# Attention's instruction order written out per head pair, and the short ends of q and k in one tile

## What was changed

The rolled loop is replaced, on each of the four engines, by a loop over head pairs in which the order of the nine units and of all other work is written out. Transposes of probabilities come three to four units behind their scores. The last 64 rows of q and of k land in one tile (`ends_in`), which takes one transpose instead of two and needs no zeros. Row maxima and thresholds have four places instead of two. GpSimd does both q splits between the thresholds of units 2 and 3.

In the diff, "..." stands for what is left out, for the most part the removed lines of the old loops.

```diff
@@ -102,8 +102,8 @@
         minus_tau = sb("minus_tau", [P, 1])
         q_scale = sb("q_scale", [P, 1])
-        neg_max = sb("neg_max", [P, 2])
-        thresh = sb("thresh", [P, 2])
+        neg_max = sb("neg_max", [P, 4])
+        thresh = sb("thresh", [P, 4])
         sums = sb("sums", [P, 2, UNITS])
         den = sb("den", [P, 2, UNITS])
@@ -168,10 +168,11 @@
-        (_, q_in, k_in, v_in, q_raw, k_raw, q_dup, k_hl, k_low, probs, pT_a, pT_b, oT_a, oT_b, back_w, raw_early, lg_parts) = at_once([
+        (_, q_in, k_in, ends_in, v_in, q_raw, k_raw, q_dup, k_hl, k_low, probs, pT_a, pT_b, oT_a, oT_b, back_w, raw_early, lg_parts) = at_once([
             ("first_slot", [P, 2 * SLOT], F32),
-            ("q_in", [P, KT, 2, D], F32),
-            ("k_in", [P, KT, 2, D], F32),
+            ("q_in", [P, JT, 2, D], F32),
+            ("k_in", [P, JT, 2, D], F32),
+            ("ends_in", [P, 2, D], F32),
             ("v_in", [P, 2, KT, 2 * D], F32),
             ("q_raw", [P, S], F32),
             ("k_raw", [P, KX], F32),
@@ -367,12 +368,7 @@
-        DELAY = 3
-        SPLITS_Q = {2: 0, 3: 1}
-        SPLITS_K = {4: 0, 5: 1}
-        PIECE_AT = (7, 8)
-        WEIGH_A = {7: (0, 1, 2), 8: (3, 4)}
@@ -429,19 +425,17 @@
         @block.sync
         def _(sp):
             def load_qk(p):
-                for src, dst, landed in ((q_pairs, q_in, q_landed[p % 2]), (k_pairs, k_in, k_landed[p % 2])):
+                for x, (src, dst, landed) in enumerate(((q_pairs, q_in, q_landed[p % 2]), (k_pairs, k_in, k_landed[p % 2]))):
                     for a in range(2):
-                        sp.dma_start(dst[:, 0:JT, a, :],
+                        sp.dma_start(dst[:, :, a, :],
                                      full_rows(src, p)[:, a, :].rearrange("p (j d) -> p j d", j=JT)
                                      ).then_inc(landed, 16)
-                    if p == 0:
-                        sp.wait_ge(tails_clear, 2)
-                    sp.dma_start(dst[0:HALF, JT, :, :], tail_rows(src, p)).then_inc(landed, 16)
+                    sp.dma_start(ends_in[x * HALF:(x + 1) * HALF, :, :], tail_rows(src, p)).then_inc(landed, 16)
             def load_v(p):
                 s = p % 2
                 if p < 2:
-                    sp.wait_ge(tails_clear, 3)
+                    sp.wait_ge(tails_clear, 1)
                 else:
                     sp.wait_ge(oT_psum, 2 * (p - 1))
                 for a in range(2):
@@ -546,8 +540,6 @@
         @block.gpsimd
         def _(pool):
-            pool.memset(q_in[:, JT, :, :], 0.0).then_inc(tails_clear, 1)
-            pool.memset(k_in[:, JT, :, :], 0.0).then_inc(tails_clear, 1)
@@ -613,7 +605,7 @@
                 pool.wait_ge(k_split, 2 * p + a + 1)
             def threshold(n):
-                b = n % 2
+                b = n % 4
                 pool.wait_ge(nmax_ready, n + 1)
@@ -675,28 +667,43 @@
             pool.tensor_scalar(x_sb[:, FULL:, TOKEN], x_sb[:, FULL:, TOKEN], tail_shift[:, 0:1], None, ALU.add
                                ).then_inc(token_numbers, 1)
             piece = 0
...
+            for p in range(PAIRS + 1):
+                n = UNITS * p
+                now, more = p < PAIRS, p + 1 < PAIRS
+                if p >= 1:
                     divisors(p - 1, JT, 2 * JT)
                     divisors(p - 1, 2 * JT, UNITS)
...
+                if now:
+                    threshold(n)
+                if p >= 1:
                     divide_tail(p - 1)
...
+                if not now:
+                    continue
+                threshold(n + 1)
+                threshold(n + 2)
+                if more:
+                    pool.wait_ge(thr_ready, n + 3)
+                    split_q(p + 1, 0)
+                    split_q(p + 1, 1)
+                threshold(n + 3)
+                threshold(n + 4)
+                if p >= 1 and piece < EARLY_PIECES:
+                    split_piece(piece)
+                    piece += 1
+                threshold(n + 5)
+                if more:
+                    pool.wait_ge(thr_ready, n + 6)
+                    split_k(p + 1, 0)
+                threshold(n + 6)
+                if more:
+                    pool.wait_ge(thr_ready, n + 7)
+                    split_k(p + 1, 1)
+                threshold(n + 7)
+                threshold(n + 8)
+                divisors(p, 0, JT)
+                if p >= 1 and piece < EARLY_PIECES:
+                    split_piece(piece)
+                    piece += 1
             for j in range(CHUNKS, EARLY):
                 if j == CHUNKS:
@@ -769,14 +776,11 @@
         @block.tensor
         def _(pe):
-            def turn_tails(p, cols):
-                if p >= 1:
-                    pe.wait_ge(q_landed[p % 2], 48 * (p // 2 + 1))
-                    pe.wait_ge(k_landed[p % 2], 48 * (p // 2 + 1))
-                for x, src in enumerate((q_in, k_in)):
-                    mm = pe.transpose(turn_bank[:, cols + x * P:cols + (x + 1) * P],
-                                      src[:, JT, :, :].rearrange("p a d -> p (a d)"), ident[:, :])
-                mm.then_inc(raw_trans, 1)
+            def turn_ends(p):
+                pe.wait_ge(q_landed[p % 2], 48 * (p // 2 + 1))
+                pe.wait_ge(k_landed[p % 2], 48 * (p // 2 + 1))
+                pe.transpose(turn_bank[:, P:2 * P], ends_in[:, :, :].rearrange("p a d -> p (a d)"), ident[:, :]
+                             ).then_inc(raw_trans, 1)
             def turn_raw(p, x, bank=out_and_back):
                 src, landed = (q_in, q_landed) if x == 0 else (k_in, k_landed)
@@ -855,44 +859,82 @@
                 mm.then_inc(x_psum, 1)
             pe.wait_ge(s_ident, 1)
...
             turn_raw(0, 0)
...
+            turn_ends(0)
             turn_raw(0, 1, ps[:, 4, :])
...
+            for p in range(PAIRS + 1):
+                n = UNITS * p
+                now, more, past = p < PAIRS, p + 1 < PAIRS, p >= 1
+                if now:
                     scores(n)
...
+                if past:
+                    turn(n - 3)
                     back(p - 1, 0)
...
+                if now:
+                    scores(n + 1)
+                if past:
+                    turn(n - 2)
+                if more:
+                    if past:
+                        pe.wait_ge(x_ready, backs_of(p - 1, 0) + 1)
+                    turn_raw(p + 1, 0)
+                if now:
+                    scores(n + 2)
+                if past:
+                    pe.wait_ge(pT_ready, tails_turned(n - 2) - 1)
+                if more:
+                    turn_ends(p + 1)
+                if past:
+                    turn_tail(n - 2)
+                if more:
+                    pe.wait_ge(raw_copied, 3 * (p + 1) + 1)
+                    turn_raw(p + 1, 1)
+                    pe.wait_ge(raw_copied, 3 * (p + 1) + 2)
+                if past:
+                    turn(n - 1)
+                if now:
+                    scores(n + 3)
+                if past:
+                    turn_tail(n - 1)
+                if now:
+                    scores(n + 4)
+                    turn(n)
+                if past:
+                    if more:
+                        pe.wait_ge(raw_copied, 3 * (p + 1) + 3)
+                    weigh(p - 1, 1, (0, 1))
+                if now:
+                    turn(n + 1)
+                if past:
+                    weigh(p - 1, 1, (2, 3, 4))
+                if now:
+                    turn_tail(n + 1)
+                if now:
+                    scores(n + 5)
+                    turn(n + 2)
+                    scores(n + 6)
+                    scores(n + 7)
+                    turn(n + 3)
+                if past:
                     back(p - 1, 1)
...
+                if now:
+                    turn_tail(n + 3)
+                if now:
+                    scores(n + 8)
+                    turn(n + 4)
+                    if p == 0:
                         pe.wait_ge(raw_copied, 3 * (p + 1) + 3)
...
+                    weigh(p, 0, (0, 1))
+                    turn(n + 5)
+                    weigh(p, 0, (2, 3, 4))
+                    turn_tail(n + 5)
             pe.wait_ge(s_const, 11)
...
@@ -1093,26 +1135,43 @@
             dve.wait_ge(s_tau_ready, 2)
             dve.wait_ge(act_loaded, 1)
...
+            for p in range(PAIRS + 1):
+                n = UNITS * p
+                now, past = p < PAIRS, p >= 1
+                if now:
                     row_max(n)
...
+                if past:
                     scale_rows(p - 1, 0)
...
+                if now:
+                    row_max(n + 1)
+                if past:
                     reciprocals(p - 1, 2 * JT, UNITS, 3)
...
+                if now:
+                    mask(n)
+                if past:
                     reciprocals(p - 1, JT, 2 * JT, 2)
...
+                if now:
+                    row_max(n + 2)
+                    mask(n + 1)
+                    row_max(n + 3)
+                    mask(n + 2)
```

(149 more changed lines are left out.)

## The program it belongs to

```python
scores = scale * np.matmul(q, k.transpose(0, 1, 3, 2))
thresh = np.max(scores, axis=-1, keepdims=True) - tau
scores = np.where(scores >= thresh, scores, -1000000000.0)
scores = scores - np.max(scores, axis=-1, keepdims=True)
attn = np.exp(scores)
attn = attn / (np.sum(attn, axis=-1, keepdims=True) + 1e-09)
attention_out = np.matmul(attn, v)
```

## Where the time went without the edit

| | |
|---|---|
| time, median of 3 | 1193.37 us (1191.22 to 1193.87) |
| the profiled execution | 1194.52 us, span 1192.5 us |
| busy in the span: TensorE matmul | 1066.7 us (89%) |
| VectorE, ScalarE, GpSimd | 680.8 (57%), 449.1 (38%), 779.4 us (65%) |
| chain that ended last: TensorE, ScalarE, VectorE | 77%, 8%, 6% of the span |

### Profiler output for the unedited kernel

The page is one execution under the profiler, slowest core; times in us unless marked ns, Lnnn a source line. Parts: engine busy times, 40 slices in busy tenths (PEclk is TensorE's granted clock), DMA queues, the critical chain, the costliest instruction groups (busy, mean ns, idle before and its releaser), DMA issues.

```text
span 1192.5 us, 19608 instructions
## 1 busy us (share of the span) xinstructions
PE 1066.7 (89%) x6444; PEld 875.4 (73%) x6445; DVE 680.8 (57%) x1240; ACT 449.1 (38%) x865; POOL 779.4 (65%) x733
## 2 busy tenths in 40 slices
PE   3888888888888527999999999989999999999997
PEld 3665666566655315888888888878998999999996
DVE  2666666666666561223223422597777778778774
ACT  2656565656565201212122221342333333333332
POOL 6666766655453176288869971286776777777765
PEclk9999999999999858999999999998999999999999
DMA  4533453353255226164546553100100100100000
GB/s 91 125 94 89 117 134 95 72 138 77 67 174 190 83 98 256 62 211 150 185 154 216 184 183 106 56 18 1 36 18 18 35 18 18 35 18 18 18 1 35
DMA packets 98295, 110.13 MB, mean 92 GB/s; under 512 B 62464, under 2 KB 62464, under 8 KB 97728
## 3 DMA queue, kind: packets, MB, share of 16 engines
q1 hardware_dynamic: 84320, 77.64, 22.7%
q10 hardware_dynamic: 10256, 19.46, 4.8%
q0 software_dynamic: 3664, 12.34, 2.8%
HBM read 67.42 MB, written 27.32 MB: 79 GB/s over the span
## 4 chain that ended last, share of the span: by engine, by line
PE 77%; ACT 8%; DVE 6%; issue 5%; POOL 2%; DMA 1%; SPq 1%; POOLq 0%; another core or an unknown queue 0%; ACTq 0%; DVEq 0%
PE ps L976 16%; PE ps L993 14%; PE ps L954 12%; PE ps L932 11%; PE ps L841 7%; PE ps L820 6%; PE ps L806 4%; PE ps L853 2%; PE ps L942 2%; ACT pT_a L1377 2%; PE ps L827 1%; ACT probs L1358 1%; ACT pT_b L1377 1%; PE ps L921 1%; ACT q_raw L1342 1%
## 5 line engine op out<-in xcount | busy, mean ns | idle before, releaser
L976 PEld LDWEIGHTS ps<-x2T,ring 128*128 128x128 f32 x1728 | 217.8, 193 | 12.4 <-DVE x2T L1208 7.7
L976 PE MATMUL ps<-x2T,ring 128*128 128x256 f32 x1728 | 220.8, 285 | 5.6 <-DVE x2T L1208 5.6
L993 PE MATMUL ps<-ring,gT 128*128 128x512 f32 x864 | 210.3, 392 | 1.6 <-DVE gT L1208 1.6
L1052 DVE TENSOR_REDUCE neg_max<-ps 128x1 f32<-128x576 f32 x144 | 109.0, 757 | 138.7 <-PE ps L806 138.6
L993 PEld LDWEIGHTS ps<-ring,gT 128*128 128x128 f32 x864 | 157.6, 188 | 32.6 <-issue 1.8
L954 PE MATMUL ps<-ring,hT 128*128 x600 | 144.7, 397 | 6.6 <-DVE hT L1208 6.5
L749 POOL TENSOR_SCALAR x_sb<-h_sq 128x512 f32<-128x512 f32 x72 | 144.3, 2005 | 6.1
L932 PE MATMUL ps<-ring,xT 128*128 x600 | 144.6, 397 | 4.1 <-issue 2.3
L567 POOL TENSOR_TENSOR ring<-x_sb,ring 128x2048 fp32r<-128x2048 f32 x30 | 138.5, 4617 | 2.5
L746 POOL TENSOR_SCALAR poly<-h_sq 128x512 f32<-128x512 f32 x72 | 48.4, 673 | 134.6 <-ACT h_sq L1472 124.5
L954 PEld LDWEIGHTS ps<-ring,hT 128*128 128x128 f32 x600 | 112.2, 190 | 29.6 <-issue 7.1
(11 more groups left out here) (166 smaller groups left out, 1494.6 us busy)
## 6 DMA issues: line engine op xcount, KB each, us to landing
x_sb<-in_moe_w_dram SPq DMA_DIRECT2D x26, 1024.0 KB, 5.9
q_dup<-q_dup SPq DMA_DIRECT2D x32, 288.0 KB, 4.0
x_sorted<-y_sb ACTq DMA_DIRECT2D x1, 6425.0 KB, 24.8
y_ranked<-y_sb ACTq DMA_DIRECT2D x25, 256.5 KB, 3.5
xs<-x_sorted ACTq DMA_DIRECT2D x22, 257.0 KB, 2.8
k_hl<-k_low SPq DMA_DIRECT2D x32, 160.0 KB, 2.4
xs<-y_ranked SPq DMA_DIRECT2D x8, 513.0 KB, 3.8
q_in<-in_q_dram SPq DMA_DIRECT2D x32, 128.0 KB, 2.7
```

The source lines that it names most:

```text
L976: mm = pe.matmul(hid(b)[:, fc * GW:(fc + 1) * GW], ring[:, at:at + P], x2T[:, px, c, :], start=(c == 0 and px + pw == 0), stop=(c == DC - ...
L993: mm = pe.matmul(out_bank(j), gT[:, b % 2, px, cols], ring[:, at:at + DM], start=(b == 0 and fc == 0 and px + pw == 0), stop=(b == NB - 1 ...
L1052: dve.tensor_reduce(neg_max[:, n % 2:n % 2 + 1], scores_of(n), AX.XY, ALU.max, negate=True).then_inc(nmax_ready, 1)
```

## A guess before measuring

TensorE was taken to pace attention, with waits mostly on ScalarE's copies out of the one transpose bank. Taking 1.6 us off each of 15 pair periods gives 24 us: 1193 - 24 = 1169 us, range 1158 to 1184.

## Measured

Run time went down by 4.7%.

| | time, us | against before |
|---|---|---|
| before | 1192.66 (1191.22 to 1193.87) | |
| changed | 1136.27 (1134.31 to 1136.88) | 0.9525 [0.9508, 0.9541] |

The changed kernel is 56 us faster, 4.75%. Forecast were 24 us, in a range that reached down to 1158.

The account below looks back on a forecast made before the run.

Parts of the forecast that it names:

- The first step that failed: TensorE in attention: 23.84 us a pair less 20.68 busy leaves about 3.1 us of waits, 47 us in 15 periods.
- The second step that failed: TensorE under the new order, filled in: 1 to 1.8 us of waits a pair stay instead of 3.1.
- The last pair: Attention's 15 pair periods: each was to gain the same 1.6 us, 24 us in all.
- The transposes of the short ends: TensorE's short transposes: one of 0.27 us per pair is taken away, the little work that the change removes.
- GpSimd's late thresholds and VectorE's late masks: Attention: late masks, and thresholds behind q and k splits, could eat the gain; last k split under 1 us to spare.
- The other side: TensorE waits for score buffers some 3.7 us a pair; periods grow 0.6 us, kernel about 1202 us; slower 0.10.
- plain sum of single waits: TensorE's waits in attention, removed or left one by one, sum to 1.3 to 2.1 us off each period.
- On the path: After attention: all 24 us reach the end, since routing and the expert stage start only when attention has ended.

## Afterwards

### Why the prediction was wrong in size and right in kind

The forecast was 24 us faster; it is 56. The main cause is the one forecast: TensorE waited for ScalarE's copies out of the single transpose bank, in six places a pair (a seventh wait, 0.2 us, was for ScalarE's copy of the weighted sums), and the new orders put scores and weighted sums there. A pair of heads fell from 23.84 to about 19.8 us, and TensorE's waits for ScalarE in it from 3.0 to 0.4 us. With only the weighted sums moved out from between two transposes again, in two places a pair, the kernel took 1155.9 us instead of 1136.3. Two terms of the sum failed: what the waits cost was put too low, and what is left of them too high. The forecast took 1.6 us off a pair. Of the 2.3 us a pair that it missed, 1.2 lie in the first term and 1.1 in the second.

**The first step that failed: waits counted as span less busy time.** The forecast took 23.84 less 20.68 us of busy TensorE as all there was to win, 3.1 us a pair or 47 us in 15 periods. The measured gain per pair, 3.93 us, is more than that bound. Where nothing is waited for, the next group starts before the record of the last one ends; where a wait follows, that same time counts as busy. Four transposes are recorded as 0.60 us in both kernels, but the next group starts 0.44 us after them when nothing is waited for, and a short transpose that had to wait for the copy started 1.29 us after them, with 0.69 us shown as idle. So each wait cost more than it showed, 0.85 against 0.69 us there, and 1.22 us a pair of what was called busy went away. Counted in this way, from start to start and less the same kind of group without a wait (0.62 us for scores, 0.41 for the transposes of q or k, 0.44 for those of probabilities), the seven waits of a pair in the kernel before cost about 4.2 us (an estimate) where 3.0 are shown.

The Trainium skill, "Perfetto Trace Analysis", section "Identifying the Most-Contended Engine", says that matmul busy time is no good measure of how close a kernel is to its limit, since matmuls are pipelined, and names the busy share of weight loading as one of two better ones. The trace agrees: weight loads were busy for 14.51 of 23.84 us, 61%, and are now busy for 14.37 of 19.91 us, 72%, while matmuls show 87% and 98%. On the overlap of records, the Trainium skill says in "TensorE: Matmul & The Clock Gate", section "Step-by-step: what each phase is for", that the drain of one matmul overlaps the start of the next, and that one by itself cannot hide it. The trace agrees: a single transpose is recorded with 0.27 us, and the one behind it starts 0.11 us later.

**The second step that failed: what was left of the waits.** The forecast had filled in the new order by hand and left 1 to 1.8 us of waits a pair. Shown as idle are 0.45 us, so 2.71 us of the 3.16 went, where 1.3 to 2.1 were forecast. Where the forecast kept about 0.5 us, behind the copies of the short ends, 0.20 us is shown. From start to start what is left is about 1.2 us (an estimate: the groups ahead of a wait, less the same group without one: 0.46 at the transposes of k, 0.3 and 0.25 at two scores, 0.2 at a short transpose). That lies inside the forecast's range, but the forecast took it from a total of idle time. So in its own terms the term was too large, and a match in the other unit is luck as far as is known.

**The last pair.** All 15 periods were forecast to gain alike. 14 gained 4.0 us each, 56 together, and the fifteenth lost 0.9. There TensorE waits 3.20 us for the last 160 KB of k, which land 6.1 us after they are sent instead of 2.4: ScalarE had started a store of 6.4 MB 0.23 us before. With one scaling of VectorE in its old place the copy goes out 1.64 us ahead of that store, lands after 2.4 us, and this wait is missing. No run moved the store alone.

**The transposes of the short ends.** The forecast counted one of 0.27 us as removed. One takes 0.11 us from start to start where two took 0.27, and with the ends in one tile and nothing else changed the kernel took 1193.75 us against 1193.83: nothing, because the wait for the copies is next and grows by what was saved.

**GpSimd's late thresholds and VectorE's late masks.** The forecast named them as what could eat the gain. In the steady pairs of the changed kernel TensorE waits for neither. VectorE does wait for a threshold and for exponents, some 0.8 and 1.6 us in a pair, off TensorE's path.

**The other side.** The forecast's strongest way to a slower kernel was that score buffers would be waited for. It did not happen, but it was close in kind: with TensorE's and ScalarE's new orders and the old ones of VectorE and GpSimd the kernel took 1181.5 us, since 2.2 us a pair of waits for masks, which hold the score buffers, and 0.8 us for GpSimd's division replaced the waits for the bank. With one step of VectorE alone in its old place, a scaling ahead of a mask, it took 1154.9 us. The new orders of VectorE and GpSimd alone took 1196.6 us, slower than before. So neither pair of engines has the gain by itself (12 us faster and 3 us slower alone, 56 together): the forecast's plain sum of single waits did not hold for the parts. Four places for maxima and thresholds matter little; with two it took 1137.3 us.

**On the path.** That all of attention's gain reaches the end was right: 55.3 us of the 57.9 between the spans are there when the expert stage begins. Where the 2 us between that point and the wide layer come from stays open. TensorE's order was not run apart from ScalarE's, nor VectorE's apart from GpSimd's, so the shares within each pair of engines are open too.

### What to carry to other kernels

Where one engine paces a stage and others hand it one buffer back and forth, count its waits from the start of each group to the start of the next, and compare with the same group where nothing is waited for; idle time alone understates what can be won, here 3.0 against about 4.2 us for the waits of a pair. Put independent work between two uses of the buffer, and then order each other engine by what the first one needs next: the first gave 12 us alone, both together 56. An instruction that waits for a late result should not stand ahead of one that the pacing engine is about to need. And look where a large transfer is started: a faster order can put it just ahead of a small one that is waited for.

### What the runs showed of the hardware

TensorE's busy time is no lower bound for the time that its work needs: 19.8 us pair periods hold the work that showed 20.68 us busy before, less one short transpose. Four transposes of one block take 0.36 to 0.59 us from start to start by what follows (0.36 to 0.39 ahead of scores, 0.53 to 0.59 ahead of weighted sums), while their record says 0.60 to 0.66 us each time. ScalarE's 0.60 us copy of the bank costs TensorE 0.86 us where nothing covers it. And a copy of 160 KB that is sent 0.2 to 0.4 us behind a store of 6.4 MB landed after 6.0 to 6.8 us in three runs, where one that was sent 1.6 us ahead of it landed after 2.4.
